# First batch's tiles with buffers of their own, low halves from PSUM, and new orders in the prologue and the dense slots

## The chip, the cores and the metric

One NeuronCore of a Trainium2 chip runs the kernel. TensorE multiplies and transposes, VectorE, ScalarE and GpSimd (POOL) work element by element, SyncE (SP) issues most transfers, POOL some. Each engine works through its own list in order and waits on semaphores. The metric is the device time of one execution in microseconds.

## What is computed

Three stages on 4 batches of 768 tokens with 512 channels, all in fp32. The first and the first half of the second are what this change touches.

```python
# attention, 8 heads of 64, chunks of 32 queries; keys: 8 memory keys and a window of 56
scores = scale * q_c @ k_full.T; a = exp(scores - max) / (sum + 1e-9); x = a @ v_full
# token mixing
theta = x @ w_theta
zr, zi = x * cos(theta), x * sin(theta)
y = w_tok_r @ zr + w_tok_i @ zi          # over the 768 tokens
u = x + y
x2 = u + relu(u @ w_ch)
# gated feed-forward: gelu, normalisation, w_sg over tokens, w_out, residual
```

## The kernel before

A batch is 6 tiles of 128 tokens (`TILES`), so there are 24 tiles n. Every product with a weight is made of three matmuls: each operand is split into a rounded half (`_h`) and the rest (`_l`), and the terms h*h, h*l and l*h are summed in PSUM.

For one tile, the steps and their lines are these. TensorE: `scores(n)` (64 small matmuls, L507), `transposes(n)` of the probabilities (4, L517), `values(n)` (L531), `transpose_x(n)` (4, L542), `theta(n)` (12 matmuls of 512 columns, L554 to L556). VectorE: `soften(n)` (maximum L816, subtraction L821), `normalise(n)` (L831, L837, L843), `split_xT(n)` (L882), `reduce_theta(n)` (L854, L857, L860: theta less its turns, for the sine), `make_z(n)` (L867), `split_z(n)` (L873). ScalarE: `exps(n)` (L1122), `copy_pt(n)` (L1129), `take_xT(n)` (L1138 rounds x transposed, L1142 copies it), `count_turns(n)` (L1150, L1153), `rest_size(n)` (L1158), `sine_cosine(n)` (L1163, L1164), `round_z(n)` (L1176). Exp and Sin need a table load between them.

The token weights are 18 pieces of 512 columns. POOL issues their loads and makes both halves of each (`split_token_piece`, L440 and L442); four staging buffers are shared with the four theta pieces, whose halves ScalarE (L1118) and VectorE (L790) make.

The token mixing sums over six z tiles i into regions of 128 channels by 384 tokens, eight regions a batch: `mix_tile(R, i)` is 6 matmuls (L566 to L568). Regions 0 to 3 of batch 0 are mixed together, z tile by z tile: `mix_first(i)`, 24 matmuls, waits for `z_split` of tile i and for 3(i + 1) token pieces. Regions 4 and later are mixed one after another, and the tiles of the next batch are worked on in slots between their z tiles ("dense slots"). `take_u(R)` (L888) adds x to a finished region.

The order is written out by hand for each engine. The part before `mix_first(0)` is the prologue: tiles 0 to 5, with tile 6 begun. In PSUM, banks 0 and 1 hold scores, 2 and 3 values, 4 the transposed probabilities, 5 theta, 6 the transposed x and later regions.

Of the kernel before, what the change touches and what calls it, by code (L numbers as in the profile page):

```python
# [4 lines left out]
F32 = mybir.dt.float32  # L5
# [5 lines left out]
P = 128  # L11
# [41 lines left out]
def build(nc, qk_in, v_in, w_theta, w_tok, w_ch, w_in, w_sg, w_out, g_in, b_in, out):  # L53
# [23 lines left out]
    U_AT = BT_AT + 18 * 2048  # L77
# [22 lines left out]
    x_first = at("x_first", [P, TILES, 2 * DM], F32, Z_AT + 4 * 2 * TILES * DM)  # L100
# [76 lines left out]
    def stage_of(n):  # L177
        if n >= GATE or n % 4 < 2:
            return w_stage[:, n % 2, :]
        return u_stage[:, n % 2, :]  # L180

    with ExitStack() as ctx:
# [10 lines left out]
        gate_loaded = ring("gate_loaded", 4)  # L193
        theta_hi = sem("theta_hi")
        theta_split = sem("theta_split")
        tok_hi = sem("tok_hi")
        tok_split = sem("tok_split")
# [19 lines left out]
        xTf_ready = sem("xTf_ready")  # L217
        xT_stored = sem("xT_stored")
# [57 lines left out]
        def x_bank(n):  # L276
            return U_BANK if n <= LAST_X else T_BANK

        def x_of(n):
            return x_first[:, n, 0:DM] if n < TILES else a_x[:, n % 2, :]  # L280
# [16 lines left out]
        def _(sp):  # L297
# [10 lines left out]
            def store_xT(n):  # L308
                i = n % TILES
                sp.wait_ge(xTf_ready, n + 1)  # L310
                sp.dma_start(xT_dram[n // TILES, :, :, i * P:(i + 1) * P], xT_f[:, :, :]).then_inc(xT_stored, 16)
# [8 lines left out]
            def load_xTr(R):  # L320
                b, r = R // REGIONS, R % REGIONS
                c, t = r // 2, r % 2
                sp.wait_ge(xT_stored, 16 * (b * TILES + (t + 1) * (TILES // 2)))
# [11 lines left out]
            for n in range(2):  # L335
                load_qk(n)
                load_v(n)
            load_qk(2)
            for n in range(TILES + 1):
                step(n)  # L340
# [74 lines left out]
        def _(pool):  # L415
# [9 lines left out]
            def load_gate_piece(n):  # L425
                _, src, _, _, cols = PIECES[n]
                if n >= 4:

                    m = n - 4 - THETAS
                    if m < 0:  # L430
                        pool.wait_ge(theta_split, n - 3)
                    else:
                        pool.wait_ge(tok_split, m + 1)
                nc.gpsimd.dma_start(stage_of(n), src[:, cols]).then_inc(gate_loaded[n % 4], 16)

            def split_token_piece(m):
# [60 lines left out]
        def _(pe):  # L497
# [13 lines left out]
            def transposes(n):  # L511
                pe.wait_ge(probs_ready, n + 1)
                if n > LAST_X + 1:
# [22 lines left out]
            def transpose_x(n):  # L536
                pe.wait_ge(x_ready, n + 1)
                if 0 < n <= LAST_X:
# [7 lines left out]
            def theta(n):  # L546
                pe.wait_ge(xT_split, n + 1)
                if n:

                    pe.wait_ge(rest_a, n)  # L550
                o = ps[:, H_BANK, :]
                for c in range(DC):
                    w = slice(c * DM, (c + 1) * DM)
                    nc.tensor.matmul(o, xT_h[:, c, :], th_h[:, w], start=(c == 0), stop=False)  # L554
                    nc.tensor.matmul(o, xT_h[:, c, :], th_l[:, w], start=False, stop=False)  # L555
                    last = nc.tensor.matmul(o, xT_l[:, c, :], th_h[:, w], start=False, stop=(c == DC - 1))  # L556
# [29 lines left out]
            transposes(0)  # L586
            scores(1)
            values(0)
            transposes(1)
            transpose_x(0)  # L590
            scores(2)
            values(1)
            pe.wait_ge(theta_split, THETAS)
            theta(0)
            for n in range(2, TILES):
# [789 lines left out]
```

## Time and profile before

| | |
|---|---|
| median of 3 runs | 757.57 us (756.97 to 761.32) |
| profiled execution, device time | 761.09 us |
| its span | 759.3 us |
| TensorE busy | 717.0 us, 94% |
| VectorE, ScalarE, POOL busy | 378.0, 294.9, 128.9 us |
| DMA moved | 76.69 MB |

A page gives the busy time of each engine, the span in 40 equal slices (each digit is a busy share in tenths), the transfers, the chain of work that ended last, and the costliest groups of instructions. The trace behind it gives every instruction with its start, its duration and, where its engine was idle before it, how long and what released it. PEclk is the granted TensorE clock as a share of full speed.

### The profile page before, as it was taken

What the parts mean: (1) busy time and instruction counts of PE and PEld (TensorE: products, weight loads), DVE (VectorE), ACT (ScalarE), POOL (GpSimd) and SP (SyncE); (2) the same over time, 40 slices, a digit from 0 to 9 for tenths busy, and PEclk for the clock granted to TensorE, in tenths of its full rate; (3) what the DMA queues carried; (4) which work ended last, traced back from release to release, by engine and by line L of the source; (5) the groups of instructions that cost most, each with busy time, mean ns of one, the idle gap of its engine ahead of it and who ended that gap; (6) DMA issues with size and microseconds to landing.
All of it is one profiled execution on the core that took longest, in us unless ns stands there. A gap on an engine that the chain in (4) does not pass through costs nothing.

```text
span 759.3 us, 15853 instructions
## 1 busy us (share of the span) xinstructions
PE 717.0 (94%) x6720; PEld 670.7 (88%) x6720; DVE 378.0 (50%) x656; ACT 294.9 (39%) x471; POOL 128.9 (17%) x135
## 2 busy tenths in 40 slices
PE   3776999979999999999999999999999999999998
PEld 2555987768889889899999999989999899998998
DVE  3557744556454734454356535453454524546153
ACT  3436627675664656562324412123121331223210
POOL 2889502100101011001270100001000100002000
PEclk9988999999999999999999999999999999999999
DMA  8877126435351563225533200120011200100002
GB/s 311 275 239 237 56 95 211 165 105 186 130 185 37 168 220 103 71 77 197 164 121 86 95 1 32 54 83 1 1 47 37 83 0 0 62 21 0 0 0 83
DMA packets 38539, 76.69 MB, mean 101 GB/s; under 512 B 3664, under 2 KB 28240, under 8 KB 37968
## 3 DMA queue, kind: packets, MB, share of 16 engines
q1 hardware_dynamic: 35280, 65.35, 25.5%
q0 software_dynamic: 3200, 10.49, 4.7%
q8 instruction: 45, 0.74, 0.4%
q14 instruction: 14, 0.11, 0.0%
HBM read 56.95 MB, written 18.87 MB: 100 GB/s over the span
## 4 chain that ended last, share of the span: by engine, by line
PE 85%; DVE 6%; ACT 5%; issue 3%; DMA 1%; POOL 0%; DVEq 0%; ACTq 0%; POOLq 0%
PE ps L696 16%; PE ps L698 16%; PE ps L697 16%; PE ps L566 8%; PE ps L568 7%; PE ps L567 7%; PE ps L554 4%; PE ps L556 3%; PE ps L555 3%; PE ps L531 2%; PE ps L507 1%; DMA w_stage<-in_theta 1%; ACT zf L1150 1%; DVE zf L857 1%; PE ps L517 1%
## 5 line engine op out<-in xcount | busy, mean ns | idle before, releaser
L566 PE MATMUL ps<-tok_h,z_h 128*128 128x384 f32 x384 | 133.8, 348 | 4.5 <-DVE z_l L873 2.4
L568 PE MATMUL ps<-tok_h,z_l 128*128 128x384 f32 x384 | 130.2, 339 | 0.0
L567 PE MATMUL ps<-tok_l,z_h 128*128 128x384 f32 x384 | 130.0, 339 | 0.0
L566 PEld LDWEIGHTS ps<-tok_h,z_h 128*128 128x128 f32 x384 | 73.0, 190 | 7.9 <-issue 2.8
L567 PEld LDWEIGHTS ps<-tok_l,z_h 128*128 128x128 f32 x384 | 73.1, 190 | 0.6
L568 PEld LDWEIGHTS ps<-tok_h,z_l 128*128 128x128 f32 x384 | 73.2, 191 | 0.0
L1066 DVE SCALAR_TENSOR_TENSOR gt<-ps,g_ln,b_sg 128x384 f32<-128x384 f32 x32 | 19.7, 617 | 95.4 <-PE ps L698 95.4
L492 POOL TENSOR_TENSOR rstd<-veps,minus_half 128x1 f32<-128x1 f32 x24 | 17.6, 734 | 287.2 <-DVE veps L1050 287.2
L696 PE MATMUL ps<-sg_h,v_h 128*128 128x384 f32 x192 | 64.1, 334 | 0.0
L697 PE MATMUL ps<-sg_l,v_h 128*128 128x384 f32 x192 | 64.1, 334 | 0.0
L698 PE MATMUL ps<-sg_h,v_l 128*128 128x384 f32 x192 | 64.1, 334 | 0.0
L465 POOL TENSOR_TENSOR xT_l<-xT_f,xT_h 128x512 fp32r<-128x512 f32 x17 | 22.6, 1332 | 216.3 <-ACT xT_f L1142 188.6
L1315 ACT ACTIVATE gd_h<-gt 128x384 fp32r<-128x384 f32 x32 | 16.8, 526 | 88.1 <-DVE gt L1072 88.1
L554 PE MATMUL ps<-theta_h,xT_h 128*128 128x512 f32 x96 | 42.9, 447 | 7.9 <-DVE xT_l L882 7.9
L854 DVE SCALAR_TENSOR_TENSOR zf<-zf,ps 128x512 f32<-128x512 f32 x24 | 16.5, 686 | 66.0 <-ACT zf L1153 66.0
L1279 ACT ACTIVATE x_h<-x_f 128x384 fp32r<-128x384 f32 x32 | 16.8, 524 | 82.9 <-DVE x_f L1013 82.9
L867 DVE TENSOR_TENSOR zf<-zf,a_x 128x1024 f32<-128x1024 f32 x18 | 22.1, 1225 | 47.6 <-ACT zf L1164 47.6
L696 PE MATMUL ps<-u_h,ch_h 128*128 128x384 f32 x128 | 42.9, 335 | 0.8 <-DVE u_l L994 0.8
L698 PE MATMUL ps<-x_h,wi_l 128*128 128x384 f32 x128 | 42.8, 334 | 0.0
L696 PE MATMUL ps<-x_h,wi_h 128*128 128x384 f32 x128 | 42.8, 334 | 0.0
L697 PE MATMUL ps<-x_l,wi_h 128*128 128x384 f32 x128 | 42.8, 334 | 0.0
L697 PE MATMUL ps<-u_l,ch_h 128*128 128x384 f32 x128 | 42.8, 334 | 0.0
(115 smaller groups left out, 1635.0 us busy)
## 6 DMA issues: line engine op xcount, KB each, us to landing
a_qk<-in_qk SPq DMA_DIRECT2D x24, 768.0 KB, 5.6
a_v<-in_v SPq DMA_DIRECT2D x24, 520.0 KB, 5.3
xT_dram<-xT_f SPq DMA_DIRECT2D x24, 256.0 KB, 2.5
u_o<-xT_dram SPq DMA_DIRECT2D x32, 192.0 KB, 2.9
uT_dram<-u_o SPq DMA_DIRECT2D x32, 192.0 KB, 2.5
u_f<-uT_dram SPq DMA_DIRECT2D x4, 1536.0 KB, 6.6
out<-o_s SPq DMA_DIRECT2D x32, 192.0 KB, 1.9
w_stage<-in_tok POOLq DMA_DIRECT2D x10, 256.0 KB, 4.6
```

Source lines behind the costliest of these rows:

```text
L465: nc.gpsimd.tensor_tensor(xT_l[:, :, :], xT_f[:, :, :], hi(xT_h[:, :, :]), ALU.subtract)\
L554: nc.tensor.matmul(o, xT_h[:, c, :], th_h[:, w], start=(c == 0), stop=False)
L555: nc.tensor.matmul(o, xT_h[:, c, :], th_l[:, w], start=False, stop=False)
L556: last = nc.tensor.matmul(o, xT_l[:, c, :], th_h[:, w], start=False, stop=(c == DC - 1))
L566: nc.tensor.matmul(o, z_h[:, s, d], tk_h[:, w], start=(s == 0), stop=False)
L567: nc.tensor.matmul(o, z_h[:, s, d], tk_l[:, w], start=False, stop=False)
L568: last = nc.tensor.matmul(o, z_l[:, s, d], tk_h[:, w], start=False, stop=(s == 2 * TILES - 1))
L696: nc.tensor.matmul(o, sh, mh, start=(k == 0), stop=False)
L697: nc.tensor.matmul(o, sh, ml, start=False, stop=False)
L698: last = nc.tensor.matmul(o, sl, mh, start=False, stop=(k == n - 1))
L867: nc.vector.tensor_tensor(z, z, x_of(n).unsqueeze(1).to_broadcast([P, 2, DM]), ALU.mult)\
L1066: ins = nc.vector.scalar_tensor_tensor(out=gt[:, r % 2, :], in0=ps[:, r % 4, 0:TH], scalar=g_ln[:, r % FC:r % FC + 1], in1=b_sg[:, half_of ...
```

## The change

Five things change.

1. The first batch's tiles no longer share the three buffers `xT_f`, `xT_h`, `xT_l`. Each has its own place: rounded and low half where `z_h` of the tile will lie (`xs_first`), x and its copied transpose where `z_l` will lie (`x_first`). `a_x` gets a third buffer.
2. `split_xT` takes x from PSUM instead of the copy in SBUF, so the copy (`copy_xT`) comes after the split and no longer ahead of it. `reduce_theta` leaves its first result in PSUM, so theta's bank is free only after the second operation (`rest_b`); the first tiles use two banks in turn (`h_bank`).
3. Theta pieces are loaded by SP into buffers of their own in `zf`; POOL starts its token loads once the second load of q and k has landed. ScalarE rounds token pieces 2, 5 and 8 (`by_act`); POOL makes their low halves.
4. The order of the prologue is new: TensorE transposes x after theta of the tile before, turns and reduction run two or three tiles behind, and ScalarE rounds x before it copies.
5. In the dense slots ScalarE does the sines of tile n - 2 instead of n - 1, and the roundings and splits of batch 1's z are spread.

ScalarE in the middle of the prologue, from one exponential to the next, before (a_p is the exponential's buffer, zf<-ps,magic counts turns, a_pt is the copied probabilities):

```order
L1122 ACTIVATE a_p<-a_p 128x512 [waits shift_ready]
L1150 ACTIVATE zf<-ps,magic 128x512 [waits theta_ready]
L1153 ACTIVATE zf<-zf,minus_magic 128x512 [waits turns_raw]
L1129 ACTIVATE a_pt<-ps 128x512 [waits pv_ready,pt_ready]
L1138 ACTIVATE xT_h<-ps 128x512 [waits theta_ready,xT_split,xps_ready]
L1142 ACTIVATE xT_f<-ps 128x512 [waits xT_stored]
```

and after:

```order
L1180 ACTIVATE a_p<-a_p 128x512 [waits shift_ready]
L1217 ACTIVATE zf<-ps,magic 128x512 [waits theta_ready]
L1195 ACTIVATE xs_first<-ps 128x512 [waits xps_ready]
L1187 ACTIVATE a_pt<-ps 128x512 [waits pv_ready,pt_ready]
L1223 ACTIVATE zf<-zf,minus_magic 128x512 [waits turns_raw]
L1205 ACTIVATE x_first<-ps 128x512 [waits xT_split,xps_ready]
L1176 ACTIVATE tok_h<-w_stage 128x512 [waits tok_loaded1]
```

The two turn steps no longer stand side by side, rounding x (L1195) comes ahead of copying the probabilities, and a token rounding (L1176) stands at the end.

VectorE in the same place, from one maximum (L816, L853) to the split of x, before:

```order
L816 TENSOR_REDUCE a_max<-ps 128x8 [waits shift_ready,scores_ready]
L821 TENSOR_TENSOR a_p<-ps,a_max 128x2x4x64 [waits pt_ready,max_ready]
L831 TENSOR_SCALAR a_sum<-ps 128x8 [waits rec_ready,pv_ready]
L837 RECIPROCAL a_rec<-a_sum 128x8 [waits x_ready,sum_eps_ready]
L843 TENSOR_TENSOR x_first<-ps,a_rec 128x2x4x64 [waits rec_ready]
L854 SCALAR_TENSOR_TENSOR zf<-zf,ps 128x512 [waits turns_ready]
L857 SCALAR_TENSOR_TENSOR zf<-zf 128x512 [waits rest_a]
L860 TENSOR_SCALAR zf<-zf 128x512 [waits rest_b]
L882 TENSOR_TENSOR xT_l<-xT_f,xT_h 128x512 [waits theta_ready,xTf_ready,xTh_ready]
```

and after:

```order
L853 TENSOR_REDUCE a_max<-ps 128x8 [waits shift_ready,scores_ready]
L875 TENSOR_SCALAR a_sum<-ps 128x8 [waits rec_ready,pv_ready]
L881 RECIPROCAL a_rec<-a_sum 128x8 [waits x_ready,sum_eps_ready]
L887 TENSOR_TENSOR x_first<-ps,a_rec 128x2x4x64 [waits rec_ready]
L861 TENSOR_TENSOR a_p<-ps,a_max 128x2x4x64 [waits pt_ready,max_ready]
L898 SCALAR_TENSOR_TENSOR ps<-zf,ps 128x512 [waits turns_ready]
L901 SCALAR_TENSOR_TENSOR zf<-zf,ps 128x512 [waits rest_a]
L904 TENSOR_SCALAR zf<-zf 128x512 [waits rest_b]
L925 TENSOR_TENSOR xs_first<-ps,xs_first 128x512 [waits xTh_ready]
```

The rows stand in nearly the same order, but the reduction (L898 to L904) is now of tile n - 3 and no longer of the tile whose theta has just ended, and the split reads ps.

VectorE at the end of batch 0's dense slots, from x of tile 11 (L843, L887) to region 7's sum (L888, L931), before:

```order
L843 TENSOR_TENSOR a_x<-ps,a_rec 128x2x4x64 [waits xps_ready,z_ready,rec_ready]
L854 SCALAR_TENSOR_TENSOR zf<-zf,ps 128x512 [waits turns_ready]
L857 SCALAR_TENSOR_TENSOR zf<-zf 128x512 [waits rest_a]
L860 TENSOR_SCALAR zf<-zf 128x512 [waits rest_b]
L867 TENSOR_TENSOR zf<-zf,a_x 128x1024 [waits x_ready,sincos_ready]
L873 TENSOR_TENSOR z_l<-zf,z_h 128x1024 [waits zh_ready] x5
L888 TENSOR_TENSOR u_o<-ps,u_o 128x384 [waits xTr_loaded3,mix_ready]
```

and after:

```order
L887 TENSOR_TENSOR a_x<-ps,a_rec 128x2x4x64 [waits xps_ready,z_ready,rec_ready]
L911 TENSOR_TENSOR zf<-zf,a_x 128x1024 [waits x_ready,sincos_ready]
L920 TENSOR_TENSOR z_l<-zf,z_h 128x1024 [waits zh_ready] x2
L898 SCALAR_TENSOR_TENSOR ps<-zf,ps 128x512 [waits turns_ready]
L901 SCALAR_TENSOR_TENSOR zf<-zf,ps 128x512 [waits rest_a]
L904 TENSOR_SCALAR zf<-zf 128x512 [waits rest_b]
L920 TENSOR_TENSOR z_l<-zf,z_h 128x1024 [waits zh_ready] x2
L911 TENSOR_TENSOR zf<-zf,a_x 128x1024 [waits x_ready,sincos_ready]
L920 TENSOR_TENSOR z_l<-zf,z_h 128x1024 [waits zh_ready]
L931 TENSOR_TENSOR u_o<-ps,u_o 128x384 [waits xTr_loaded3,mix_ready]
```

Before, the reduction of tile 10 stood ahead of its product (L867) and of all five splits of z (L873 x5). Now the product of tile 9 and two splits (L911, L920 x2) come first, and then the reduction of tile 10. ScalarE rounds two z tiles ahead of the sines of tile 10 and three behind them, where it rounded five behind.

```diff
+    xs_first = at("xs_first", [P, TILES, 2, DM], F32R, Z_AT)
+    x_first = at("x_first", [P, TILES, 2, DM], F32, Z_AT + 4 * 2 * TILES * DM)
...
+        if n < THETAS:
+            return zf[:, 2 * TILES - THETAS + n, :]
+        if n >= GATE or (n - THETAS) % 4 < 2:
...
+        def h_bank(n):
+            return U_BANK + 1 if n < TILES and n % 2 == 0 else H_BANK
 
         def x_of(n):
-            return x_first[:, n, 0:DM] if n < TILES else a_x[:, n % 2, :]
+            return x_first[:, n, 0, :] if n < TILES else a_x[:, n % 3, :]
+
+        def by_chunk(t):
+            return t.rearrange("q (c t) -> q c t", t=P)
+
+        def xTf_of(n):
+            return by_chunk(x_first[:, n, 1, :]) if n < TILES else xT_f[:, :, :]
+
+        def xTh_of(n):
+            return by_chunk(xs_first[:, n, 0, :]) if n < TILES else xT_h[:, :, :]
+
+        def xTl_of(n):
+            return by_chunk(xs_first[:, n, 1, :]) if n < TILES else xT_l[:, :, :]
...
+                if by_act(m):
+                    pool.wait_ge(tok_hi_act, sum(by_act(k) for k in range(m + 1)))
+                else:
+                    nc.gpsimd.tensor_scalar(h[:, cols], stage_of(n), 1.0, None, ALU.mult).then_inc(tok_hi, 1)
+                    pool.wait_ge(tok_hi, sum(not by_act(k) for k in range(m + 1)))
...
+            pool.wait_ge(qk_loaded[1], 16)
+            for m in range(4):
+                load_token_piece(m)
...
+            for n in range(TILES + 1):
                 transposes(n)
-                transpose_x(n - 1)
                 scores(n + 1)
                 values(n)
-                theta(n - 1)
-            transposes(TILES)
-            transpose_x(TILES - 1)
-            scores(TILES + 1)
-            values(TILES)
-            theta(TILES - 1)
-            transpose_x(TILES)
-
-
-            pe.wait_ge(xTf_ready, LAST_X + 1)
+                if n == 1:
+
+                    pe.wait_ge(theta_split, THETAS)
+                if n:
+                    theta(n - 1)
+                transpose_x(n)
+
+
+            pe.wait_ge(xTf_ready, TILES)
+            pe.wait_ge(rest_b, TILES - 1)
...
+                if n >= TILES:
+
+                    pe.wait_ge(rest_b, n)
+                elif n >= 2:
+                    pe.wait_ge(rest_b, n - 1)
+                o = ps[:, h_bank(n), :]
...
-                nc.vector.scalar_tensor_tensor(out=rest, in0=turns, scalar=-PI_A, in1=th,
+                nc.vector.scalar_tensor_tensor(out=th, in0=turns, scalar=-PI_A, in1=th,
                                                op0=ALU.mult, op1=ALU.add).then_inc(rest_a, 1)
                 dve.wait_ge(rest_a, n + 1)
-                nc.vector.scalar_tensor_tensor(out=turns, in0=turns, scalar=-PI_B, in1=rest,
+                nc.vector.scalar_tensor_tensor(out=turns, in0=turns, scalar=-PI_B, in1=th,
                                                op0=ALU.mult, op1=ALU.add).then_inc(rest_b, 1)
                 dve.wait_ge(rest_b, n + 1)
...
-                dve.wait_ge(xTf_ready, n + 1)
-                if n:
-
-                    dve.wait_ge(theta_ready, n)
-                nc.vector.tensor_tensor(xT_l[:, :, :], xT_f[:, :, :], hi(xT_h[:, :, :]), ALU.subtract)\
+                nc.vector.tensor_tensor(xTl_of(n), by_chunk(ps[:, x_bank(n), :]), hi(xTh_of(n)), ALU.subtract)\
...
+            for n in range(3, TILES + 1):
+                find_max(n)
+                normalise(n - 1)
+                shift(n)
+                reduce_theta(n - 3)
+                split_xT(n - 1)
...
+            for n in range(2, TILES - 1):
+                exps(n)
+                count_turns(n - 2)
+                round_xT(n - 1)
                 copy_pt(n)
-                take_xT(n - 1)
-                exps(n + 1)
-                count_turns(n - 1)
+                round_turns(n - 2)
+                copy_xT(n - 1)
+                round_token_piece(3 * n - 4)
...
+            for n in range(TILES + 3, 2 * TILES):
                 copy_pt(n)
+                rest_size(n - 2)
+                sine_cosine(n - 2)
                 exps(n + 1)
-                if n > TILES + 1:
-                    count_turns(n - 1)
+                take_turns(n - 1)
                 take_xT(n)
```

## Rows read from the trace of the kernel before

**Rows 1.** The page: busy times, and TensorE's row of the 40 slices.

```profile
PE 717.0 (94%) x6720; PEld 670.7 (88%) x6720; DVE 378.0 (50%) x656; ACT 294.9 (39%) x471; POOL 128.9 (17%) x135
...
PE   3776999979999999999999999999999999999998
```

**Rows 2.** Stretches: length; PE, PEld, DVE, ACT, POOL busy; PEclk; DMA share; GB/s.

```profile
40.00:50.00 10.00, 7.15 (x149) 5.71 (x150) 6.02 (x11) 3.50 (x6) 8.79 (x9) 0.84 0.75 244
...
50.00:60.00 10.00, 7.79 (x152) 6.17 (x152) 6.20 (x11) 3.50 (x6) 9.05 (x9) 0.84 0.64 204
...
150.00:180.00 30.00, 25.71 (x367) 22.39 (x366) 20.93 (x28) 21.87 (x29) 2.58 (x2) 0.94 0.39 129
...
240.00:760.00 520.00, 514.94 (x3563) 494.30 (x3561) 245.74 (x459) 164.48 (x283) 47.25 (x55) 1.00 0.20 66
...
60.40:63.40 3.00, 3.00 (x8) 0.50 1.05 426
```

**Rows 3.** Timeline of one prologue tile: start, duration, instruction, idle before.

```profile
54.20 0.60 PE L517 MATMUL ps<-ident,a_p 128*128 128x128 f32 x4
...
54.40 0.69 ACT L1150 ACTIVATE zf<-ps,magic 128x512 f32<-128x512 f32 x1 [2.40 <-PE ps L556]
...
54.64 0.60 PE L542 MATMUL ps<-ident,x_first 128*128 128x128 f32 x4
...
55.17 0.86 PE L507 MATMUL ps<-a_qk 64*32 64x64 f32 x64
...
55.75 0.58 ACT L1129 ACTIVATE a_pt<-ps 128x512 f32<-128x512 f32 x1
...
55.88 0.69 DVE L854 SCALAR_TENSOR_TENSOR zf<-zf,ps 128x512 f32<-128x512 f32 x1 [3.51 <-ACT zf L1153]
...
56.38 0.86 PE L531 MATMUL ps<-a_v,a_pt 64*32 64x65 f32 x64 [0.36 <-ACT a_pt L1129]
...
57.96 1.09 DVE L882 TENSOR_TENSOR xT_l<-xT_f,xT_h 128x512 fp32r<-128x512 f32 x1
...
59.10 0.50 PE L554 MATMUL ps<-theta_h,xT_h 128*128 128x512 f32 x1 [1.86 <-DVE xT_l L882]
```

**Rows 4.** Timeline of TensorE: theta(0), transposes(2), first mixing, transposes(7).

```profile
21.25 0.47 PE L554 MATMUL ps<-theta_h,xT_h 128*128 128x512 f32 x1 [0.62 <-DVE xT_l L882]
...
24.11 0.60 PE L517 MATMUL ps<-ident,a_p 128*128 128x128 f32 x4
...
75.83 0.44 PE L566 MATMUL ps<-tok_h,z_h 128*128 128x384 f32 x1 [1.80 <-ACT xT_f L1142]
...
107.37 0.60 PE L517 MATMUL ps<-ident,a_p 128*128 128x128 f32 x4
```

**Rows 5.** Timeline of POOL, token pieces; and the page's row of token loads.

```profile
50.06 1.50 POOL L440 TENSOR_SCALAR tok_h<-w_stage 128x512 fp32r<-128x512 f32 x1
...
73.08 2.00 POOL L440 TENSOR_SCALAR tok_h<-u_stage 128x512 fp32r<-128x512 f32 x1
...
79.68 2.46 POOL L440 TENSOR_SCALAR tok_h<-w_stage 128x512 fp32r<-128x512 f32 x1
...
82.23 2.19 POOL L442 TENSOR_TENSOR tok_l<-w_stage,tok_h 128x512 fp32r<-128x512 f32 x1
...
85.96 1.29 POOL L442 TENSOR_TENSOR tok_l<-w_stage,tok_h 128x512 fp32r<-128x512 f32 x1
...
w_stage<-in_tok POOLq DMA_DIRECT2D x10, 256.0 KB, 4.6
```

**Rows 6.** Timeline of TensorE in the dense slots.

```profile
131.24 0.86 PE L531 MATMUL ps<-a_v,a_pt 64*32 64x65 f32 x64 [1.80 <-ACT a_pt L1129]
...
149.63 0.63 PE L517 MATMUL ps<-ident,a_p 128*128 128x128 f32 x4
...
169.12 0.48 PE L566 MATMUL ps<-tok_h,z_h 128*128 128x384 f32 x1 [2.38 <-DVE z_l L873]
...
178.52 0.66 PE L542 MATMUL ps<-ident,a_x 128*128 128x128 f32 x4
```

More of the change, by code:

```diff
@@ L585, in _ @@
             scores(0)
[L586 to L595, printed above, removed]
+            for n in range(TILES + 1):
                 transposes(n)
-                transpose_x(n - 1)
                 scores(n + 1)
                 values(n)
-                theta(n - 1)
-            transposes(TILES)
-            transpose_x(TILES - 1)
-            scores(TILES + 1)
-            values(TILES)
-            theta(TILES - 1)
-            transpose_x(TILES)
-            pe.wait_ge(xTf_ready, LAST_X + 1)
+                if n == 1:
+                    pe.wait_ge(theta_split, THETAS)
+                if n:
+                    theta(n - 1)
+                transpose_x(n)
+            pe.wait_ge(xTf_ready, TILES)
+            pe.wait_ge(rest_b, TILES - 1)
             pe.wait_ge(x_ready, LAST_X + 1)
@@ L907, in _ @@
             make_z(1)
+            split_xT(TILES)
             reduce_theta(TILES - 1)
-            split_xT(TILES)
+            find_max(TILES + 1)
             split_z(1)
-            soften(TILES + 1)
-            for n in range(2, TILES - 1):
+            shift(TILES + 1)
+            for n in range(2, TILES):
                 make_z(n)
                 split_z(n)
-            make_z(TILES - 1)
             reduce_theta(TILES)
-            split_z(TILES - 1)
             for R in range(4):
@@ L941, in _ @@
             normalise(n + 4)
+            make_z(n + 2)
+            split_z(TILES)
+            split_z(TILES + 1)
             reduce_theta(n + 3)
+            split_z(TILES + 2)
+            split_z(TILES + 3)
             make_z(n + 3)
-            for i in range(TILES - 1):
-                split_z(TILES + i)
+            split_z(TILES + 4)
             take_u(7)
@@ L1199, in _ @@
             count_turns(TILES - 1)
-            take_xT(TILES)
-            for n in range(2, TILES - 1):
-                rest_size(n)
-                sine_cosine(n)
-                round_z(n - 1)
-            count_turns(TILES)
-            rest_size(TILES - 1)
-            sine_cosine(TILES - 1)
-            round_z(TILES - 2)
-            round_z(TILES - 1)
-            exps(TILES + 1)
-            for n in range(TILES + 1, 2 * TILES):
+            round_xT(TILES)
+            round_turns(TILES - 1)
+            rest_size(3)
+            sine_cosine(2)
+            round_z(1)
+            copy_xT(TILES)
+            rest_size(4)
+            sine_cosine(3)
+            round_z(2)
+            count_turns(TILES)
+            rest_size(5)
+            sine_cosine(4)
+            round_z(3)
+            round_turns(TILES)
+            sine_cosine(5)
+            round_z(4)
+            exps(TILES + 1)
+            round_z(5)
+            n = TILES + 1
+            copy_pt(n)
+            rest_size(n - 1)
+            sine_cosine(n - 1)
+            exps(n + 1)
+            take_xT(n)
+            copy_pt(n + 1)
+            exps(n + 2)
+            take_turns(n)
+            take_xT(n + 1)
+            for n in range(TILES + 3, 2 * TILES):
                 copy_pt(n)
+                rest_size(n - 2)
+                sine_cosine(n - 2)
                 exps(n + 1)
-                if n > TILES + 1:
-                    count_turns(n - 1)
+                take_turns(n - 1)
                 take_xT(n)
-                rest_size(n - 1)
-                sine_cosine(n - 1)
-            for i in range(TILES - 1):
-                round_z(TILES + i)
             n = 2 * TILES
-            count_turns(n - 1)
+            round_z(n - 6)
+            round_z(n - 5)
+            rest_size(n - 2)
+            sine_cosine(n - 2)
+            round_z(n - 4)
+            round_z(n - 3)
+            round_z(n - 2)
+            take_turns(n - 1)
             copy_pt(n)
```

196 lines of the change are left out of this document (121 added, 75 removed).

## Prediction

> **What bounds the kernel now.** I read the page first, then stretches, then the instructions of one tile. TensorE is busy for 717.0 us of the span, but its row of 40 slices (19 us each) has low digits only in the first four and one 7 in the ninth [rows 1]. The stretches say the same: 7.8 of 10 us busy at 50 to 60, and 7.2 at 40 to 50, with a granted clock of 0.84, 25.7 of 30 at 150 to 180, and 514.9 of 520 after 240 [rows 2]. After 240 there is nothing to gain, and the diff does not go there. So the sum has two terms: the time until the first batch's mixing matmuls are through, and the token-mixing regions of batch 0 with batch 1's tiles between them.
>
> Names: T, S, V, X, H are the transposes of probabilities, scores, values, transpose of x, and theta of a tile; M(i) is the mixing of z tile i into four regions.
>
> *The prologue's loop.* In a tile of it [rows 3], H(3)'s end (T starts at 54.20) releases the turns on ScalarE (54.40), these release VectorE's reduction (55.88), which stands ahead of the split of x (57.96), which releases H(4) at 59.10. That chain takes 4.9 us; TensorE's other work beside it is over when V ends (56.38 + 0.86), and it idles 1.86 us of every such tile and more of others. Theta itself, 12 matmuls, takes 2.86 us at full clock (21.25 to 24.11, [rows 4]); at 60.4 to 63.4 the granted clock was 0.50, the 1.2 GHz level [rows 2], after TensorE had idled 1.86 us. From H(0) at 21.25 to M(0) at 75.83 [rows 4] the prologue takes 54.6 us.
>
> *The mixing.* From M(0) at 75.83 to T(7) at 107.37 there are 156 mixing matmuls and H(6). With 2.8 us for H(6) and about 1.7 us lost to one spell at half clock as in [rows 2], a mixing matmul comes to 27.0/156 = 0.173 us: 4.16 us for each M, 1.04 for a z tile of one region. M(5) therefore began at 107.37 - 2.08 - 4.16 = 101.1.
>
> **The change, part by part.**
>
> *Start.* Theta pieces move from POOL's queue to SP's, between the first loads, and exps(0) no longer stands behind two roundings. But scores of tile 2 still need a third load, and the four splits of theta still lie on VectorE. I take H(0) at 20.2 instead of 21.25 (bounds: 19, all landings unhindered, and 22.5, one landing late) and X(1) at 23.5.
>
> *Loop.* With the split ahead of the reduction and low halves from PSUM, the recurrence is X(n) to X(n+1): X 0.53, T 0.53, S 0.79, V 0.80, H 2.79 = 5.4 us by the start distances in [rows 3, 4]. Beside it ScalarE must count turns (0.69) ahead of rounding x and copying the probabilities [rows 3], which lets V begin 1.9 us after X where T and S are over at 1.85; VectorE has 5.4 us of work a tile, and its split starts 1.4 us after X, ready before V ends. So 5.5 us by the engines. DMA: at 50 to 60 one tile's loads and store and 2.6 token pieces (2.0 MB) cost 6.4 us of all queues; at 40 to 50 2.4 MB cost 7.5 [rows 2]. A shorter tile carries 1.1 pieces (0.29 MB) less: 5.5 to 6.6 us. I take 5.8 a tile, between 5.5 and 6.6: X(4) = 23.5 + 3 x 5.8 = 40.9.
>
> *Token halves.* Three of 18 roundings go to ScalarE, which saves POOL 1.5 us each [rows 5]. But ScalarE is in order. Piece 2 is rounded only behind copy_xT(1), at about X(1) + 3.6 = 27.1, while POOL, which now starts at about 13 and takes 3.8 us a piece (six pieces from 50.06 to 73.08, [rows 5]), is there at 20.6: it idles 6.5 us. Piece 8 is the other way round: POOL issues its load only after piece 4, at 36.1, a token load takes 4.6 us to land [rows 5], and ScalarE stands at it from 38.3 to 40.7. Behind it wait exps(5) and two Abs, so V(5) is 2.15 us late: X(5) = 40.9 + 5.5 + 2.15 = 48.6.
>
> *To M(0).* exps(6) is followed by Sin with its table load, 2.5 us ahead of copy_pt(6); V(6) and H(5) are late by that, H(5) ends at X(5) + 8.3. VectorE then has make_z(0), reduction 4, normalise(6), split_z(0): 4.1 to 9.7. M(0) starts at X(5) + 9.8 = 58.4, against 75.83. M(0), H(6), M(1) to M(4): 4.16 + 2.8 + 16.6 = 23.6, and 1.7 us for one half-clock spell after those waits: TensorE reaches M(5) at 83.7.
>
> *The last token piece.* M(5) needs all 18. POOL: pieces 0 and 1 from 13 to 20.6, idle to 27.1, then piece 2 and its load 1.9, pieces 3 to 13 (two of them without rounding) 9 x 3.8 + 2 x 2.2 = 38.6, pieces 14 to 17 without a load 4 x 2.85 = 11.4: 79.0. Against that, VectorE's z products and splits lie beside POOL's pieces now: the row at 79.68 took 2.46 us for 1.50 [rows 5], and the last four pieces of before took 14.2 us (73.08 to 87.25, the end of the last row) for 11.4. I add 4.5 (bounds 2 and 9): 83.5. Both roads end at about 84; M(5) starts at 84 for 101.1: **17.1 us gained**. Region loads on SP wait for the same piece; they land about 3 us behind it, before region 4 starts at 88.2.
>
> *Dense slots.* V waited 1.8 us on ScalarE for tiles 9, 10 and 11 (one of the three in [rows 6]), since copy_pt stood behind Sin of the tile before. Now copy_pt(n) follows take_xT(n-1) and the sines of n-2: for 9 and 10 this gives 2 x 1.87 = 3.7 us. From T(11) at 149.63 to X(12) at 178.52 [rows 6] before took 28.9 us, with V's wait, 2.38 us before region 8 and a half-clock spell. After: V(11) at 3.6, X(11) at 7.3, region 7's last four z tiles to 12.1. But reduction 10 now stands behind split_z(6) and split_z(7), whose roundings ScalarE starts at 9.7; they end at 13.05, and H(11) now waits for the reduction's second operation (rest_b), at 14.5. Region 8 starts at 17.3. split_z(8), (9), make_z(10), round_z(10) and take_turns(11) stand ahead of copy_pt(12), at 25.1; V(12) 25.7, reduction 11 and the softmax to 28.6, X(12) at 29.8: **0.9 us lost**. Net 2.8. Bounds for that stretch: 2 us worse, if the wait of 2.4 before H(11) brings a half-clock spell, and 6 us better, if ScalarE gets there earlier than I have it.
>
> *PSUM sources.* VectorE's operation from PSUM (55.88) takes 0.69 us, no more than the best SBUF one, so I price the new source at nothing; it also frees the split from slow rows such as 57.96, which took 1.09 us [rows 3]. The Trainium skill (VectorE: DVE Perf Modes, the TRN2 errata) has 62 cycles more for a PSUM source than for SBUF; at 13 such operations in the prologue that is under 1 us, and the trace doesn't show it.
>
> Sum: 17.1 + 2.8 = 19.9 us. The profiled run took 761.09 us with a span of 759.3, 3.5 above the median 757.57; the gain lies in waits, so I take it from the median: **757.6 - 19.9 = 737.7 us**.
>
> **Rivals.**
>
> *A: tokens and VectorE exclude each other.* Each z product or split, 1.2 us, stops POOL for its whole length. Ten of them lie before piece 17: 79.0 + 12 = 91. M(5) at 91, gain 10.1 + 2.8: **744.7**. For it: 2.46 beside 1.50, and the split's 1.09. Against: six such operations (7.2 us) beside the last four pieces of before cost 2.8 us. The Trainium skill (SBUF — State Buffer, "Who interferes with whom") has just this rule, an exclusive lock when VectorE has two SBUF inputs; by it M(5) would start at 91; the trace agrees in part. Chance 0.17.
>
> *B: transfers set the tile.* 6.6 us a tile: four tiles cost 3.2 us more, M(5) at 87, **741**. Share of DMA in [rows 2] of 0.64 to 0.75 speaks for little slack. Chance 0.13.
>
> *C: the dense slots lose their waits.* If the waits before H(11) and V(12) don't form, that stretch takes 23 us: gain 17.1 + 3.7 + 5.9, **731**. Chance 0.2.
>
> *D: the loop stays.* If some wait (bank release by rest_b, the blocked ScalarE) keeps the tile at 10 us, only the dense slots gain: **755**. Against: no such wait comes out of the order. Chance 0.04.
>
> *E, slower: POOL starves.* If VectorE, now busy nearly without pause beside POOL, makes every token piece as slow as the slowest row, 2.46 + 2.19 (the piece from 79.68 to 84.38), then 15 x 2.46 + 18 x 2.19 + 13 of issues and gaps + 13 of start + 6.5 of idling = 108.8; M(5) 7.7 us later than before, less 2.8: **762.5**. It decides from 4.1 us for an average piece on; the whole prologue of before held 3.8 with VectorE 50 to 70% busy. Chance 0.03.
>
> Forecast: chance 0.43. A measurement of this kernel can tell about 1% (7.6 us) from no change. Range: 730 (C, and a bit) to 748 (A with a late start); outside stay D, E and tails, about 0.2. Faster by over 1%, below 750: 0.94. Within 1%: 0.04. Slower by over 1%: 0.02.
>
> **What would show it.** X to X 5.5 to 6 us apart from 23.5 on and a granted clock near 1.0 in 25 to 45; POOL idle for 6 us before tok_l of piece 2; ScalarE idle 2 us before its third token rounding; M(0) at 58; the last tok_l ending at 79 to 87, with M(5) next to it; no wait before V(9) and V(10); a wait of 2.5 us before H(11). I am wrong if the loop takes over 7 us a tile, or if tok_l's last end passes 92.

## The result, and the profile after it

The changed kernel took **749.14 us** (median of 4 runs, 747.96 to 750.50) against 757.27 us (756.49 to 761.32) for the kernel before, run beside it: a ratio of 0.9883, interval 0.9863 to 0.9903. It is 1.2% faster by that ratio and 1.1% by the two medians. Foretold were 737.7 us, with a range of 730 to 748: the direction was right, the size 11.4 us too hopeful, and the result lies 1.1 us beyond the range. The profiled run took 749.84 us with a span of 748.1; the profiled run of before took 761.09, so between the two profiles the gain is 11.25 us.

The page of the kernel after, to be held against [rows 1]:

```profile
PE 712.4 (95%) x6720; PEld 666.9 (89%) x6720; DVE 373.1 (50%) x656; ACT 294.9 (39%) x474; POOL 124.5 (17%) x128
...
PE   3888799969999999999999999999999999999998
...
L613 PE MATMUL ps<-tok_h,z_h 128*128 128x384 f32 x384 | 133.3, 347 | 5.0 <-POOL tok_l L484 4.0
```

The low digits of slices 2 to 4 (7, 7, 6) have become 8s, a 7 stands in the fifth, and the 7 of the ninth has become a 6. The costliest group now names a wait that before did not have: 4.0 us for POOL's token halves.

Timeline of TensorE after (start, duration, instruction, idle before it in brackets): scores(2), theta(0), transposes of x(1), M(0), M(5), transposes(7), transposes(11), theta(11), V(12), X(12).

```profile
18.99 1.17 PE L551 MATMUL ps<-a_qk 64*32 64x64 f32 x63 [1.90 <-DMA a_qk<-in_qk]
...
23.39 0.79 PE L601 MATMUL ps<-theta_h,xs_first 128*128 128x512 f32 x1 [2.34 <-DVE theta_l L827]
23.98 0.63 PE L602 MATMUL ps<-theta_l,xs_first 128*128 128x512 f32 x1
24.41 0.63 PE L603 MATMUL ps<-theta_h,xs_first 128*128 128x512 f32 x1
...
28.68 0.99 PE L586 MATMUL ps<-ident,x_first 128*128 128x128 f32 x4
...
63.20 0.41 PE L613 MATMUL ps<-tok_h,z_h 128*128 128x384 f32 x1 [0.62 <-DVE z_l L920]
...
91.16 0.69 PE L613 MATMUL ps<-tok_h,z_h 128*128 128x384 f32 x1 [3.99 <-POOL tok_l L484]
...
98.94 0.60 PE L561 MATMUL ps<-ident,a_p 128*128 128x128 f32 x4
...
137.47 0.63 PE L561 MATMUL ps<-ident,a_p 128*128 128x128 f32 x4
...
152.52 0.76 PE L601 MATMUL ps<-theta_h,xT_h 128*128 128x512 f32 x1 [2.96 <-DVE zf L901]
...
163.49 0.86 PE L575 MATMUL ps<-a_v,a_pt 64*32 64x65 f32 x64 [0.84 <-ACT a_pt L1187]
...
167.54 0.66 PE L586 MATMUL ps<-ident,a_x 128*128 128x128 f32 x4 [1.94 <-DVE a_x L887]
```

These rows split the gain. T(7) moved from 107.37 [rows 4] to 98.94: 8.43 us won, where 17.1 were foretold. From T(7) to T(11) after takes 38.53 us and before 42.26 (149.63 in [rows 6]): 3.73 won, foretold 3.7. From T(11) to X(12) 30.07 against 28.89: 1.18 lost, foretold 0.9. From X(12) to the end both take 580.7 us, within 0.2. So the dense slots came out as worked out, and but for 0.3 us all of the miss between the profiles lies ahead of T(7).

There POOL and ScalarE stand like this (piece 2, ScalarE's rounding of pieces 2 and 8, the last piece):

```profile
32.56 1.28 POOL L484 TENSOR_TENSOR tok_l<-u_stage,tok_h 128x512 fp32r<-128x512 f32 x1 [8.87 <-ACT tok_h L1176]
...
31.76 0.64 ACT L1176 ACTIVATE tok_h<-u_stage 128x512 fp32r<-128x512 f32 x1
...
46.39 0.63 ACT L1176 ACTIVATE tok_h<-w_stage 128x512 fp32r<-128x512 f32 x1 [2.15 <-DMA w_stage<-in_tok]
...
89.84 1.26 POOL L484 TENSOR_TENSOR tok_l<-w_stage,tok_h 128x512 fp32r<-128x512 f32 x1
```

POOL stood still for 8.87 us ahead of piece 2 (foretold 6.5) and got going again at 32.56 (foretold 27.1); its last row ends at 91.10 (83.5), and M(5) starts next to it.

In the stretch where z tiles and tokens run side by side, POOL's rows and VectorE's, kernel after:

```profile
75.49 1.51 POOL L482 TENSOR_SCALAR tok_h<-u_stage 128x512 fp32r<-128x512 f32 x1
77.08 2.07 POOL L484 TENSOR_TENSOR tok_l<-u_stage,tok_h 128x512 fp32r<-128x512 f32 x1
79.13 2.46 POOL L482 TENSOR_SCALAR tok_h<-u_stage 128x512 fp32r<-128x512 f32 x1
81.67 2.07 POOL L484 TENSOR_TENSOR tok_l<-u_stage,tok_h 128x512 fp32r<-128x512 f32 x1
...
76.78 1.23 DVE L920 TENSOR_TENSOR z_l<-zf,z_h 128x1024 fp32r<-128x1024 f32 x1 [1.13 <-ACT z_h L1246]
77.92 2.32 DVE L911 TENSOR_TENSOR zf<-zf,x_first 128x1024 f32<-128x1024 f32 x1
```

The split from 76.78 lies on tok_l for 0.9 us, and tok_l takes 2.07 us for its 1.28. Then the product "starts" at 77.92, but it has 2.32 us for a 1.21 us operation. Read so, it stands until tok_l is over at 79.15 and runs then, and now tok_h waits, 2.46 us for 1.50: the two engines take turns, 4.59 us for a piece without a load instead of 2.85.

### The profile page after: what moved, and what is told of

It reads as the page before. It is cut to its first block, busy times and chain, and to the rows that moved or that the text cites. A ratio compares the mean times of both kernels' runs of the same rounds, so it can differ in the third digit from the quotient of the medians.

```text
span 748.1 us, 15885 instructions
## 1 busy us (share of the span) xinstructions
PE 712.4 (95%) x6720; PEld 666.9 (89%) x6720; DVE 373.1 (50%) x656; ACT 294.9 (39%) x474; POOL 124.5 (17%) x128
## 4 chain that ended last, share of the span: by engine, by line
PE 80%; DVE 4%; ACT 2%; issue 2%; ACTq 0%; DVEq 0%
PE ps L733 16%; PE ps L734 16%; PE ps L735 16%; PE ps L613 7%; PE ps L615 7%; PE ps L614 7%; PE ps L601 2%; PE ps L603 2%; PE ps L602 2%; PE ps L575 2%; PE ps L551 1%; DVE z_l L920 1%; PE ps L586 1%; PE ps L561 1%; ACT z_h L1246 1%
## 5 line engine op out<-in xcount | busy, mean ns | idle before, releaser
L735 PE MATMUL ps<-u_h,ch_l 128*128 128x384 f32 x128 | 42.8, 334 | 0.0
L735 PE MATMUL ps<-gd_h,wo_l 128*128 128x384 f32 x128 | 42.8, 334 | 0.0
L733 PE MATMUL ps<-gd_h,wo_h 128*128 128x384 f32 x128 | 42.8, 334 | 0.0
```

The source lines that it names most:

```text
L733: nc.tensor.matmul(o, sh, mh, start=(k == 0), stop=False)
L735: last = nc.tensor.matmul(o, sl, mh, start=False, stop=(k == n - 1))
```

## The experiments

Theory 1, from these rows: the token halves on POOL set M(5), through where ScalarE rounds (piece 2 late, piece 8 waited for) and through the collisions with VectorE. Rival: transfers and the loop itself set it.

**POOL rounds all 18 pieces.**

```
-        return m in (2, 5, 8)
+        return False
-                round_token_piece(3 * n - 4)
```

> The change, but POOL rounds all 18 token pieces again; ScalarE rounds none. Theory 1 (ScalarE's place in line keeps POOL idle before piece 2, and the last piece is the gate of M(5)): POOL runs from 16.2 us without a pause, 14 pieces of 3.8 and 4 of 2.85 us make 80.8, and about 6 us lost beside VectorE's z operations make the last tok_l end at 86 to 87 instead of 91.1; ScalarE no longer stands 2.15 us at piece 8, TensorE reaches M(5) at 85; T(7) at 92.5 to 94 instead of 98.9, time 743 to 744. Theory 2 (transfers: token loads land too late whoever rounds): POOL waits for loads, the last tok_l stays at 90 to 91, T(7) at 98 or later, time 749 to 751.

Measured: 748.55 us (746.54 to 750.54), ratio 0.9868 (0.9818 to 0.9918), no better than the change. POOL no longer paused, but its last row is late all the same:

```profile
87.77 2.04 POOL L484 TENSOR_TENSOR tok_l<-w_stage,tok_h 128x512 fp32r<-128x512 f32 x1
...
89.86 0.44 PE L613 MATMUL ps<-tok_h,z_h 128*128 128x384 f32 x1 [1.19 <-POOL tok_l L484]
...
96.95 0.60 PE L561 MATMUL ps<-ident,a_p 128*128 128x128 f32 x4
```

T(7) at 96.95 lies between the two expectations (92.5 to 94, and 98 or later), and the time is nearer to the rival's 749 to 751 than to the 743 to 744 of theory 1. The 4.5 us of roundings that POOL does itself again eat up the pause, and its rows are 8.0 us longer than their own times in sum, where I had put 6. TensorE waits 1.19 us for tok_l. It would have come late without that too: in the values of tile 3 it stood for 3.62 us, with nothing in the profile that it waited for. So this run alone decides nothing between the two.

**ScalarE rounds pieces 5, 7 and 9 instead of 2, 5 and 8.** The thought is that POOL comes to each of them after ScalarE has rounded it.

```
-        return m in (2, 5, 8)
+        return m in (5, 7, 9)
-                round_token_piece(3 * n - 4)
+                round_token_piece(2 * n + 1)
```

> The change, but ScalarE rounds pieces 5, 7 and 9 instead of 2, 5 and 8, at the same three places. Theory 1: POOL comes to each of them after ScalarE, and ScalarE finds each loaded: no pause on either; last tok_l at 16.2 + 11 x 3.8 + 3 x 2.2 + 4 x 2.85 + 6 = 82; TensorE then comes to M(5) by its own chain at 85, without idle time and without the half-clock spell behind it: T(7) at 91 to 92, time 741 to 743. Theory 2 (transfers): as after, 749; or no better than with POOL rounding all.

Measured: 744.53 us (743.62 to 745.53), ratio 0.9824 (0.978 to 0.9868). POOL has no pause, ends early, and the row at M(5) has no wait for it any more:

```profile
80.93 1.30 POOL L484 TENSOR_TENSOR tok_l<-w_stage,tok_h 128x512 fp32r<-128x512 f32 x1
...
90.72 0.60 PE L561 MATMUL ps<-ident,a_p 128*128 128x128 f32 x4
```

T(7) at 90.72 is half a microsecond from the 90.2 that the prediction had, and 8.2 us earlier than in the first profile of after. Not all of that is the edit's, since theta(0) began at 21.04 here and at 23.39 there. In the next run, whose prologue is that of after and whose theta(0) began at 20.80, T(7) stands at 94.84: 4.1 us are left for the edit. The whole time says about the same, 4.6 us below after by the medians, and 3.1 below its second measurement further down (747.64); all four times lie below all eight of after. So theory 1 holds in this: the choice of the three pieces is worth 3 to 4.6 us. The rival isn't refuted, since ScalarE still stood 2.23 us for the load of piece 7 and 2.65 for that of piece 9. Behind X(12) this profile lost 1.9 us more than after, and the granted clock was 0.52 from 157.5 to 164.

**Reduction ahead of the splits** (the dense slots; one line moved ahead of two):

```
             make_z(n + 2)
+            reduce_theta(n + 3)
             split_z(TILES)
             split_z(TILES + 1)
-            reduce_theta(n + 3)
```

> The change, but VectorE reduces theta of tile 10 ahead of the splits of z 6 and 7, not behind. T(7) stays at 98.9. Theory 1: H(11) loses its wait of 2.96 us and the half-clock spell behind it (1.7 us), and nothing takes its place: X(12) about 4 us earlier, time 745. Rival: the wait returns at V(12) and X(12), because z 10 and the turns of tile 11 are as late as before: X(12) at most 1 us earlier, time 748 to 749.

Measured: 744.62 us (742.35 to 745.36), ratio 0.9824 (0.978 to 0.9867). The wait before H(11) is gone, and from T(7) to X(12) it takes 64.94 us:

```profile
94.84 0.60 PE L561 MATMUL ps<-ident,a_p 128*128 128x128 f32 x4
...
159.78 0.65 PE L586 MATMUL ps<-ident,a_x 128*128 128x128 f32 x4 [1.96 <-DVE a_x L887]
```

After took 68.60 (98.94 to 167.54), so do the two kernels above (68.62 each): 3.66 us, as expected (about 4). The median fell by 4.5 us against the first measurement of after and by 3.0 against the second.

The other half of what was expected failed: the prologue is that of after, and T(7) was not at 98.9 but at 94.84. Theta(0) began 2.6 us earlier, as its load came in time, but at X(5) 0.15 us of that were left (53.68 against 53.83). ScalarE's third rounding waited 4.92 us for its load, and TensorE behind it 2.90:

```profile
44.60 0.63 ACT L1176 ACTIVATE tok_h<-w_stage 128x512 fp32r<-128x512 f32 x1 [4.92 <-DMA w_stage<-in_tok]
...
45.80 1.11 PE L561 MATMUL ps<-ident,a_p 128*128 128x128 f32 x4 [2.90 <-ACT a_p L1180]
```

The last tok_l ended at 87.80, and M(5) started at 87.85 behind a wait of 1.21 us for it.

**The kernels before and after once more.** Before, a single run:

> The kernel before, unchanged, for a second profile. The profile of before was taken in an execution of 761.1 us, 3.5 us above the median. If executions differ by where half-clock spells fall, this one has another number or place of spells and T(7) at 103 to 106, with the time at 757. If they differ after 195 us, T(7) is at 107.4 again.

It took 760.51 us, 2.3 above the median of the runs beside it, with T(7) at 107.05, not 103 to 106. From X(12) to the end it took 580.5 us, as its first profile (580.8), so no trace shows where the shorter executions of before are shorter. The changed kernel:

> The changed kernel, unchanged, for a second profile beside the others. In the profile of after, H(0) began at 23.39 behind a late third load and ran at half clock; in the two runs of the same prologue since, H(0) began at 20.8 to 21.1. If that is one execution's chance, H(0) is at 20.8 to 21.1 here, POOL idles about 4.3 us before piece 2, the last tok_l ends at 86 to 88 and T(7) is at 95 to 97; the time is 748 to 750 all the same, since the median never held the late one.

It took 747.64 us (747.15 to 748.37), ratio 0.9835 (0.9797 to 0.9873). S(2) again waits for its load and theta(0) starts at 23.29, piece 2's tok_l at 31.23; the last tok_l ends at 88.91 and T(7) stands at 95.98, 3.0 us earlier than in the first profile. So the late start, expected at 20.8 to 21.1, is no accident of one run, nor is it there in every one (20.80 with the reduction moved). T(7) lies in the expected 95 to 97 by luck, as the early theta(0) that this rested on did not come. It varies by 4.1 us between three executions of this prologue; in one of them a spell at half clock followed M(5)'s wait, in the first profile of after:

```profile
91.00:94.50 3.50, 3.35 (x11) 3.35 (x12) 0.47 (x1) 0.00 (x0) 0.10 (x1) 0.53 0.59 171
```

(Columns as in [rows 2]; the clock is 0.53, the 1.2 GHz level, behind 4.0 us of idling.)

**All three together.** Pieces 5, 7, 9, the reduction first, and the last theta piece split ahead of the split of x(0), so that theta(0) does not wait for it (2.34 us after).

```
+            split_theta_piece(3)
             split_xT(0)
             find_max(2)
             normalise(1)
-            split_theta_piece(3)
```

> The change with three edits: ScalarE rounds token pieces 5, 7 and 9; VectorE reduces theta of tile 10 ahead of the splits of z 6 and 7; VectorE splits the fourth theta piece ahead of the split of x 0. If the gains of the first two (4.6 and 4.5 us) lie in different places and add, and H(0) starts 1.8 us earlier as TensorE no longer waits for the fourth theta piece: T(7) at 89, T(7) to X(12) 65.0, time 738 to 740. Rival: the token pieces are the gate again once TensorE comes earlier, T(7) stays at 90.7 and the time at 741.

Measured: **741.38 us** (738.67 to 741.88), ratio 0.9739 (0.9698 to 0.978). This beats both kernels: 2.6% under before. H(0) starts at 19.46 without a wait, M(5) waits for its own z tile and no longer for POOL:

```profile
19.46 0.79 PE L601 MATMUL ps<-theta_h,xs_first 128*128 128x512 f32 x1
...
86.76 0.41 PE L613 MATMUL ps<-tok_h,z_h 128*128 128x384 f32 x1 [0.16 <-DVE z_l L920]
...
93.08 0.60 PE L561 MATMUL ps<-ident,a_p 128*128 128x128 f32 x4
```

T(7) at 93.08 instead of 89 is the miss; the median lies 1.4 us over what was expected. Theta(0) began 1.6 us earlier than with pieces 5, 7 and 9 alone, yet X(5) stands at 51.48 against 51.25 and T(7) 2.4 us later, so the third edit shows no gain. On the way TensorE stood 1.79 us in the values of tile 2 without a releaser in the profile, and ScalarE 1.87 and 3.16 us for token loads. Behind X(5) a stretch (columns as in [rows 2]) ran at half clock:

```profile
56.00:62.00 6.00, 6.00 (x76) 4.76 (x77) 5.86 (x9) 2.49 (x4) 5.37 (x4) 0.50 0.90 295
```

Starts in the profiles so far, in us; the first three have the same prologue:

| | theta(0) | X(1) | X(5) | last tok_l ends | M(5) | T(7) |
|---|---|---|---|---|---|---|
| foretold | 20.2 | 23.5 | 48.6 | 83.5 | 84 | 90.2 |
| after | 23.39 | 28.68 | 53.83 | 91.10 | 91.16 | 98.94 |
| after, second profile | 23.29 | 27.59 | 53.21 | 88.91 | 88.96 | 95.98 |
| reduction first | 20.80 | 25.25 | 53.68 | 87.80 | 87.85 | 94.84 |
| POOL rounds all | 21.10 | 25.55 | 54.49 | 89.81 | 89.86 | 96.95 |
| pieces 5, 7, 9 | 21.04 | 26.32 | 51.25 | 82.23 | 84.47 | 90.72 |
| all three edits | 19.46 | 23.15 | 51.48 | 83.18 | 86.76 | 93.08 |

An earlier start is mostly lost again by X(5): the four tiles from X(1) on take 24.9 to 28.9 us.

**Then also V(12)'s wait.** On top of it copy_pt(12) goes ahead of round_z(10), the softmax of tiles 13 and 12 ahead of reduction 11, and X(7) one z tile later.

```
+            copy_pt(n)
             round_z(n - 2)
             take_turns(n - 1)
-            copy_pt(n)
...
-            reduce_theta(n - 1)
             soften(n + 1)
             normalise(n)
+            reduce_theta(n - 1)
             make_z(n - 1)
...
-                            transpose_x(n)
+                                transpose_x(n)
+                    if R == 4 and i == 4:
+                        transpose_x(LAST_X + 1)
```

> As e4, and in the dense slots: ScalarE copies the probabilities of tile 12 ahead of rounding z 10; VectorE normalises tile 12 ahead of reducing theta of tile 11; X(7) is moved one z tile later. Theory: the waits before V(12) (1.85 us in e3), X(12) (1.96) and X(7) (1.2) go and nothing takes their place: T(7) to X(12) 60.5 instead of 65.0, time 4 us below e4, 734 to 736. Rival: the work behind them on VectorE (product and split of z 11) is late instead and TensorE waits for it in region 8's last z tile: less than 1.5 us below e4.

Measured: 743.66 us (742.12 to 746.34), ratio 0.9767 (0.9729 to 0.9805): no better than without it, in its median 2.3 us slower. From T(7) to X(12) it takes 62.5 us (64.9), and the next row gives it back:

```profile
157.03 0.66 PE L586 MATMUL ps<-ident,a_x 128*128 128x128 f32 x4 [1.51 <-DVE a_x L889]
...
163.75 1.09 PE L561 MATMUL ps<-ident,a_p 128*128 128x128 f32 x4 [3.96 <-ACT xT_f L1207]
```

The pieces moved ahead pushed reduction 11, its sines and the copy of x(12) behind, and T(13) stands 3.96 us for that copy. From X(12) to the end it takes 5.5 us more than with the three edits alone, 3.96 of them this wait. Both theories of this run fell short: the waits were real, but removing them moved the stall by one tile.

**The collisions by themselves.** First the product of tiles 2 to 5 on 64 columns instead of 1024 (the rest of z stays sine and cosine, so this kernel leaves work out).

```
+                k, w = (1, 64) if 2 <= n < TILES else (2, DM)
-                z = zf[:, 2 * i:2 * i + 2, :]
+                z = zf[:, 2 * i:2 * i + k, 0:w]
...
```

> The change, but the z products of tiles 2 to 5 cover only 64 of 1024 columns (the rest of z stays the bare sine and cosine). In after, POOL's token halves took 6.5 us more between 20 and 95 us than at their usual 1.50 and 1.28 us. Theory 1 (a VectorE operation with two SBUF inputs holds POOL): without four of the long products POOL loses 2.5 to 4 us less, and no tok_l of 2.07 us is left where a product stood. Rival (POOL is slowed by transfers or by itself): the excess stays at 5.5 to 7 us.

A single run, 748.08 us. In sum POOL's token rows were 4.5 us longer than their own times, after 6.5 and 5.6 (the kernel after, twice), less of a fall than theory 1 wanted (2.5 to 4), but under the rival's 5.5 to 7. The rows are clearer than the sum:

```profile
80.85 2.04 POOL L484 TENSOR_TENSOR tok_l<-w_stage,tok_h 128x512 fp32r<-128x512 f32 x1
82.87 1.49 POOL L482 TENSOR_SCALAR tok_h<-w_stage 128x512 fp32r<-128x512 f32 x1
84.44 2.05 POOL L484 TENSOR_TENSOR tok_l<-w_stage,tok_h 128x512 fp32r<-128x512 f32 x1
...
80.52 1.23 DVE L921 TENSOR_TENSOR z_l<-zf,z_h 128x1024 fp32r<-128x1024 f32 x1 [1.13 <-ACT z_h L1247]
81.66 1.32 DVE L912 TENSOR_TENSOR zf<-zf,x_first 128x64 f32<-128x64 f32 x1
```

A product of 64 columns takes 1.32 us here: it stands for the 1.23 us that tok_l still needs. Behind it tok_h is back at 1.49, a piece takes 3.59 us instead of 4.59, and what is left, 2.04, is the split's share. Then both operations with one SBUF source each (the product with x is left out, and the low half is a scaled copy):

```
+                if n < TILES:
+                    nc.vector.tensor_scalar(z, z, 1.0, None, ALU.mult).then_inc(z_ready, 1)
...
+                if n < TILES:
+                    nc.vector.tensor_scalar(z_l[:, 2 * i:2 * i + 2, :], zf[:, 2 * i:2 * i + 2, :],
+                                            0.001, None, ALU.mult).then_inc(z_split, 1)
...
```

> The kernel after, with VectorE's two operations on a z tile of the first batch (tiles 0 to 5) made from ONE SBUF source each, written over the same bytes as before: the product with x is left out (the tile is multiplied by 1.0 in place) and the low half is a scaled copy of the tile; all else stays. Theory 1 (exclusion, read from the rows of the kernel after: a POOL row grows by as much as a VectorE operation with two SBUF sources lies on it, and that operation waits for POOL's row): no token row beside these operations is longer than its own time by more than 0.3 us (1.50 for tok_h, 1.28 for tok_l; after had 2.07 and 2.46 there), none of VectorE's z operations takes 2.3 us, a token piece in the stretch 70 to 85 takes 3.8 us with its load and 2.9 without one instead of 4.6, and the last tok_l ends 4 to 5 us earlier than in the kernel after, at 84 to 86 (79 to 80 if the start is the early one). Theory 2 (POOL is slowed by any traffic of VectorE on the SBUF, however many sources an instruction has): rows of 2 us stay, the excess stays 4 us or more, and the last tok_l ends at 88 or later.

A single run, 745.61 us. Between the two expectations again: 4.2 us of excess, last tok_l ending at 87.48, a piece without a load 3.59 us.

```profile
77.42 1.94 POOL L482 TENSOR_SCALAR tok_h<-u_stage 128x512 fp32r<-128x512 f32 x1
79.44 1.61 POOL L484 TENSOR_TENSOR tok_l<-u_stage,tok_h 128x512 fp32r<-128x512 f32 x1
...
79.14 0.77 DVE L924 TENSOR_SCALAR z_l<-zf 128x1024 fp32r<-128x1024 f32 x1 [1.13 <-ACT z_h L1253]
79.83 1.77 DVE L912 TENSOR_SCALAR zf<-zf 128x1024 f32<-128x1024 f32 x1
```

A one-source operation of 0.68 us still stands for tok_l's end (1.77) and still stops tok_h (1.94 for 1.50). So it is not the number of sources: theory 1 fell in that part. What held of it is that an engine stands while the other's operation runs, and that shorter operations cost less. Theory 2 was right that the excess stays at 4 us or more, but it isn't any traffic. In the kernel after, 11 of POOL's 33 token rows have no VectorE operation from SBUF to SBUF beside them. Ten of them have operations with a PSUM source or target there, 9.8 us in sum, and the longest exceeds its own time by 0.03 us. All 6.5 us of excess lie in the other 22.

The Trainium skill (SBUF — State Buffer, "Who interferes with whom") has it so: VectorE with two SBUF inputs, or in a two-port mode that a tensor_scalar can enter, needs a port pair that it shares with GpSimd, and the pair is locked and not split; with one SBUF input outside these modes it doesn't need the pair. The rows agree where tok_l is the other side (2.07 us for 1.28). Where VectorE comes upon a running tok_h they do so in part only:

```profile
62.90 1.51 POOL L482 TENSOR_SCALAR tok_h<-u_stage 128x512 fp32r<-128x512 f32 x1
...
62.98 1.63 DVE L911 TENSOR_TENSOR zf<-zf,x_first 128x1024 f32<-128x1024 f32 x1
```

Here the product lies on tok_h for 1.43 us and grows by 0.42 alone, with tok_h not at all longer. In the same profile a split of theta (16.48) lies wholly on tok_h and takes 0.84 us for 0.69. How long a one-source rounding of POOL really holds VectorE is open.

## Why the prediction missed, step by step

- **Start: wrong, by 5.2 us.** H(0) was put at 20.2, between 19 and 22.5, and stood at 23.39 and 23.29 in the two profiles of after: the third load came 1.9 us late (18.99), then theta_l, behind the split of x on VectorE, held it 2.3 more. Its 12 matmuls then started 0.43 us apart instead of 0.23 (before, [rows 4]), so X(1) was at 28.68 and not 23.5. The bound took in one late landing, not the slow matmuls behind it. Of the two the slow matmuls are the steady part: from theta(0) to X(1) all nine profiles with the new prologue take 3.7 to 5.3 us, where 3.3 were foretold.
- **Loop: right in size here, in part by luck.** X stands at 28.68, 34.49, 41.29, 46.85, 53.83: 5.8, 6.8, 5.6 and 7.0 us, the last with piece 8's wait, against 5.8 and 7.65, the 6.8 with 1.02 us of standing in the values of tile 3; over all four 25.15 against 25.1. The granted clock was 1.00 throughout. In the other profiles the four tiles took up to 28.9 us (table above), with 4.92 us of ScalarE's waiting for a load in one and 3.62 us of TensorE's standing in another, so a tile was priced too low; the first of these is a wait for a transfer, what the second is stays open. M(0) came at 63.20, 4.8 late, here the start's error; but with theta(0) at 20.80 it still came at 62.71.
- **Token halves, "The last token piece": the failed step.** M(5) at 84 and the 17.1 us worked out from it did not come: the three profiles of this prologue have 91.16, 88.96 and 87.85. The places were right (POOL's pause before piece 2, ScalarE's wait at piece 8, M(5) next to the last tok_l), the sizes not. POOL restarts 5.5 us late, which is the start's error handed on through ScalarE's order, and collisions cost 6.5 instead of 4.5. That makes 91.1 for 83.5. TensorE would have reached M(5) at 87.2, so with POOL in time 3.2 of the 7.2 us would still be lost. The step fails without the late start too: with theta(0) at 20.80 POOL restarted at 28.89, 1.8 late, its collisions cost 6.9, and the last tok_l ended at 87.80. (POOL's own start, put at about 13, was 16.17; the pause before piece 2 hid that.)
- **M(5) to T(7): wrong by 1.5 us.** I gave a half-clock spell to the stretch before M(5); it came behind the wait for POOL, and 7.78 us passed where before took 6.24. In the second profile of after they were 7.02, without such a spell.
- **Dense slots: right.** No wait before V(9), V(10) and V(11), 2.96 us before H(11) (foretold 2.5), 1.18 lost for 0.9.
- **PSUM sources at nothing: right.** The split from PSUM takes 0.69 us, as before's operation [rows 3]; and, as POOL's rows in the kernel after show, it is the form that doesn't collide with POOL; the split of before from SBUF took up to 1.74.
- **Sum taken from the median: wrong by 2.8 us.** Against the profiled run 19.9 us give 741.2, and 749.84 was measured: 8.6 short. The rest of 11.4 is that the profile of before stood 3.5 above the median that the sum started from, and that of after 0.7 above its own. Perhaps part of what was counted as gained was time that the median execution of before doesn't lose; no trace shows it.
- **Rivals.** A had the mechanism of the collisions, and its 91 for M(5) met 91.16, but by another road: it had 12 us of collisions and no late start, where 6.5 us and a start 5.2 us late were measured. Its total, 744.7, missed too. B (transfers set the tile, 28.3 us for four) did not occur in the profile of after, but three of the other five profiles of the table have 28.3 to 28.9; it was not as wrong as this one profile makes it. C, D and E did not occur. Of the two signs of error named ahead, the profile of after passed neither (tok_l 91.1 under 92, 6.3 us a tile), so they were too wide to catch this; those three profiles pass the first, with 7.1 to 7.2 us a tile.

Not settled: why scores(2)'s load lands 2 us later in some of these runs than in others (S(2) doesn't wait with the reduction first, 0.49 us with all three edits together, 2.33 in the second profile of after); what TensorE stands for in the middle of its values, 0.9 to 4.0 us in tiles 2 and 3 of most of these profiles, those of before too; and what decides where half-clock spells fall. Two profiles of the same kernel have them in different places.

## What to carry to other kernels

When work of an in-order helper engine is handed to another in-order engine, write down when each will be at the hand-over: which three pieces it was (5, 7, 9 for 2, 5, 8) made 3.1 to 4.6 us here, where the whole change brought 8.1 by its medians. Where VectorE and GpSimd run side by side, take each overlap of GpSimd's work with a VectorE operation from SBUF to SBUF as time that one of them may stand (here up to 1.1 us each, 6.5 in sum), and one with a PSUM operand as free. Bounds on the start belong on every hand-over behind it, but a start won is not an end won: here 2.6 us won at theta(0) had shrunk to 0.15 four tiles on. One profile is one execution, and two more of the same prologue moved M(5) by 3.3 us. A wait taken out of a full queue must be followed one tile further.

## What the runs showed of the hardware, unforeseen

- VectorE's record of an operation includes its standing: 1.32 us for 64 columns, 2.32 us for a 1.21 us product. A mean per group hides this.
- The first theta's 12 matmuls ran 0.43 us apart in a stretch for which the profile's granted clock reads 1.00 (23.4 to 28.6). With the reduction first they ran at the same pace from 22.1 to 25.0, and there the column reads 0.50, the 1.2 GHz level. At the start of this program durations tell more than that column.
